# Values product of split float32 attention: high and low parts of one head in one matmul, quadrants summed by VectorE

## The edit

For later pairs the probabilities' high and low parts of one head stand side by side, 128 + 128 columns, and the values' high and low parts of one head side by side, 64 + 64 columns. One matmul for each head and half gives four quadrants: rows 0 to 63 and 64 to 127 by columns 0 to 127 and 128 to 255. For head 0 the rows are high, low, for head 1 low, high. ScalarE copies one quadrant of each head to the other head's rows in SBUF (`cross_x`); VectorE adds the quadrant high x high, then high x low (`sum_x`); the low x low quadrant is not used. ScalarE makes the high part from the sum (`high_x`), VectorE the low part (`low_x`).

```diff
             def split_v(j):
-                hi, lo = v_hi[:, j % 2, kept], v_lo[:, j % 2, kept]
+                hi, lo = v_stack[:, j % 2, kept, 0:4:3], v_stack[:, j % 2, kept, 1:3]
...
             def transpose_p(j):
                 elif j > AHEAD:
-                    pe.wait_ge(x_lo_done, 2 * (j - AHEAD))
+                    pe.wait_ge(x_summed, 4 * (j - AHEAD))
...
             def weighted_values(j):
-                dst = ps[:, o_bank(j), 0:2 * P]
-                for half in halves(j):
-                    c = slice(2 * half * P, 2 * (half + 1) * P)
-                    pe.matmul(dst, v_hi[:, s, half], pt_hi[:, s, c], start=half == halves(j)[0], stop=False)
-                    pe.matmul(dst, v_lo[:, s, half], pt_hi[:, s, c], start=False, stop=False)
-                    mm = pe.matmul(dst, v_hi[:, s, half], pt_lo[:, s, c], start=False, stop=half == halves(j)[-1])
+                for h in range(2):
+                    dst = ps[:, o_bank(j), h * W:(h + 1) * W]
+                    for half in halves(j):
+                        mm = pe.matmul(dst, v_stack[:, s, half, 2 * h:2 * h + 2].rearrange("p a d -> p (a d)"),
+                                       pt_stack[:, s, half, h].rearrange("p l c -> p (l c)"),
+                                       start=half == halves(j)[0], stop=half == halves(j)[-1])
                 mm.then_inc(o_ready, 1)
...
# ScalarE
             def split_p(j):
-                act.activation(pt_hi[:, j % 2, c], ps[:, p_bank(j), c], ACT.Copy).then_inc(pt_hi_done, 1)
+                act.activation(p_part(j, 0), p_bank_part(j), ACT.Copy).then_inc(pt_hi_done, 1)
...
-            def split_x(j):
-                i, hp = divmod(j, KD)
+            def cross_x(j):
                 act.wait_ge(o_ready, j + 1)
                 for h in range(2):
-                    r = slice(h * D, (h + 1) * D)
-                    act.activation(xT_hi[r, hp, i * P:(i + 1) * P], ps[r, o_bank(j), h * P:(h + 1) * P],
-                                   ACT.Copy).then_inc(x_hi_done, 1)
+                    r, other = (slice(a * D, (a + 1) * D) for a in (h, 1 - h))
+                    act.activation(x_all[r, 0], ps[other, o_bank(j), h * W:h * W + P], ACT.Copy).then_inc(x_crossed, 1)
+
+            def high_x(j):
+                i, hp = divmod(j, KD)
+                act.wait_ge(x_summed, 4 * (j - AHEAD + 1))
+                act.activation(xT_hi[:, hp, i * P:(i + 1) * P], x_all[:, 1], ACT.Copy).then_inc(x_hi_done, 1)
...
                 if attend and AHEAD < j <= PAIRS:
-                    split_x(j - 1)
+                    cross_x(j - 1)
...
                     inverse(n)
+                if attend and AHEAD < j <= PAIRS:
+                    high_x(j - 1)
                 if attend and AHEAD <= j + 1 < PAIRS:
                     high_k(j + 1)
...
# VectorE
             def low_p(j):
-                dve.tensor_tensor(pt_lo[:, j % 2, c], ps[:, p_bank(j), c], pt_hi[:, j % 2, c].bitcast(F32),
-                                  ALU.subtract).then_inc(pt_lo_done, 1)
+                dve.tensor_tensor(p_part(j, 1), p_bank_part(j), p_part(j, 0).bitcast(F32), ALU.subtract
+                                  ).then_inc(pt_lo_done, 1)
...
+            def sum_x(j):
+                if j > AHEAD:
+                    dve.wait_ge(x_lo_done, j - AHEAD)
+                dve.wait_ge(x_crossed, 2 * (j - AHEAD + 1))
+                for h in range(2):
+                    r = slice(h * D, (h + 1) * D)
+                    dve.tensor_tensor(x_all[r, 1], ps[r, o_bank(j), h * W:h * W + P], x_all[r, 0], ALU.add
+                                      ).then_inc(x_summed, 1)
+                for h in range(2):
+                    r = slice(h * D, (h + 1) * D)
+                    dve.wait_ge(x_summed, 4 * (j - AHEAD) + 2 + h)
+                    dve.tensor_tensor(x_all[r, 1], ps[r, o_bank(j), h * W + P:(h + 1) * W], x_all[r, 1], ALU.add
+                                      ).then_inc(x_summed, 1)
+
             def low_x(j):
                 i, hp = divmod(j, KD)
-                for h in range(2):
-                    r = slice(h * D, (h + 1) * D)
-                    tok = slice(i * P, (i + 1) * P)
-                    dve.wait_ge(x_hi_done, 2 * (j - AHEAD) + h + 1)
-                    dve.tensor_tensor(xT_lo[r, hp, tok], ps[r, o_bank(j), h * P:(h + 1) * P],
-                                      xT_hi[r, hp, tok].bitcast(F32), ALU.subtract).then_inc(x_lo_done, 1)
+                tok = slice(i * P, (i + 1) * P)
+                dve.wait_ge(x_hi_done, j - AHEAD + 1)
+                dve.tensor_tensor(xT_lo[:, hp, tok], x_all[:, 1], xT_hi[:, hp, tok].bitcast(F32), ALU.subtract
+                                  ).then_inc(x_lo_done, 1)
...
                 if attend and AHEAD < j <= PAIRS:
-                    low_x(j - 1)
+                    sum_x(j - 1)
                 if ends_block(n):
                     block_end(n, [2])
                 if attend and AHEAD <= j < PAIRS:
                     negated_scores(j)
                 if ends_block(n):
                     block_end(n, [3])
+                if attend and AHEAD < j <= PAIRS:
+                    low_x(j - 1)
                 if attend and AHEAD <= j + 1 < PAIRS:
                     low_k(j + 1)
                 if attend and AHEAD <= j < PAIRS:
                     inverse_sums(j)
```

More of the change, by code:

```diff
@@ L103, in attention_mlp_mlp @@
         q_stack = sb("q_stack", [P, 2, 2, P], F32R)
[L104 to L107, removed]
+        pt_stack = sb("pt_stack", [P, 2, 2, 2, 2, P], F32R)
+        v_stack = sb("v_stack", [P, 2, 2, 4, D], F32R)
         ident = sb("ident", [P, P], F32)
@@ L136, in attention_mlp_mlp, with p_part, p_bank_part @@
         x_all = cut(11264, 2, P)
+        def p_part(j, hl):
+            view = pt_stack[:, j % 2, halves(j)[0]:halves(j)[-1] + 1, :, hl]
+            return view[:, 0] if len(halves(j)) == 1 else view.rearrange("p s h c -> p (s h) c")
+        def p_bank_part(j):
+            cols = ps[:, p_bank(j), half_cols(j, 2 * P)]
+            return cols.rearrange("p (a c) -> p a c", c=P)
         raw = cut(4608, 2, 4, P)
@@ L201, in attention_mlp_mlp @@
         early_x_done = sem("early_x_done")
+        x_crossed = sem("x_crossed")
+        x_summed = sem("x_summed")
         x_hi_done = sem("x_hi_done")
@@ L429, in split_v @@
                 kept = half_cols(j, 1)
-                src = v_in[:, i % 2, kept, hp * P:(hp + 1) * P]
+                src = v_in[:, i % 2, kept, hp * P:(hp + 1) * P].rearrange("p s (h d) -> p s h d", h=2)
                 pool.wait_ge(v_in_s[i % 2], 16 * fills(i)[1])
@@ L614, in x_ready @@
                 else:
-                    pe.wait_ge(x_lo_done, 2 * (j - AHEAD + 1))
+                    pe.wait_ge(x_lo_done, j - AHEAD + 1)
             def h_bank(n):
@@ L783, in split_p @@
                     act.wait_ge(o_ready, j - 1)
-                c = half_cols(j, 2 * P)
-                act.activation(pt_hi[:, j % 2, c], ps[:, p_bank(j), c], ACT.Copy).then_inc(pt_hi_done, 1)
+                act.activation(p_part(j, 0), p_bank_part(j), ACT.Copy).then_inc(pt_hi_done, 1)
             def make_tables(hp):
```

## The program it belongs to

```python
scores = scale * np.matmul(q, k.transpose(0, 1, 3, 2)) + bias     # 2 x 8 heads x 768 x 64
scores = np.where(keep, scores, -1e9)
a = softmax(scores)
x = np.matmul(a, v).astype(np.float32)      # -> (1536 tokens, 512)
h = x @ w_in                                # 512 x 2048
x = np.maximum(0.01 * h, h) @ w_out         # 2048 x 512
h = x @ moe2_w_in
g = P(h) / (Q(h) + 1e-06)                   # polynomials in h, |h|, h*h
out = g @ moe2_w_out
```

## Where the time went without the edit

| | us |
|---|---|
| median of 3 runs | 643.18 (641.76 to 643.46) |
| profiled execution, its time | 641.62 |
| its span | 639.8 |
| TensorE matmul (PE) busy | 614.1 (96%) |
| VectorE (DVE) busy | 439.0 (69%) |
| ScalarE (ACT) busy | 363.6 (57%) |
| GpSimd (POOL) busy | 460.7 (72%) |

### Profiler output for the unedited kernel

How to read it: one execution, slowest core, us unless ns; L and a number is a source line. 1 busy time by engine, 2 the same in 40 slices (tenths; PEclk the granted TensorE clock), 3 DMA queues, 4 the chain that set the end, 5 groups by cost and what they waited for, 6 DMA issues and landing times.

```text
span 639.8 us, 9408 instructions
## 1 busy us (share of the span) xinstructions
PE 614.1 (96%) x2900; PEld 501.7 (78%) x2900; DVE 439.0 (69%) x966; ACT 363.6 (57%) x809; POOL 460.7 (72%) x598
## 2 busy tenths in 40 slices
PE   2898899999999999999999999999999999999996
PEld 1556688888878888888888888888888888888884
DVE  4673477667687776734222269888888888888885
ACT  3774355555566555623222267666676666866664
POOL 5675878888877888777766676777666767776652
PEclk9999799999999999999999999999999999999999
DMA  7765054741212121003333310000010000100001
GB/s 164 198 169 161 7 138 127 215 140 34 66 34 80 38 66 34 18 5 98 99 99 99 99 33 1 1 1 0 2 67 0 2 0 2 67 1 1 1 1 66
DMA packets 63575, 38.95 MB, mean 61 GB/s; under 512 B 8736, under 2 KB 57888, under 8 KB 63520
## 3 DMA queue, kind: packets, MB, share of 16 engines
q1 hardware_dynamic: 63520, 38.29, 20.8%
HBM read 34.08 MB, written 3.15 MB: 58 GB/s over the span
## 4 chain that ended last, share of the span: by engine, by line
PE 91%; DVE 4%; POOL 3%; issue 1%; ACT 1%; DMA 1%; SPq 0%; DVEq 0%; POOLq 0%
PE ps L649 41%; PE ps L680 39%; PE ps L580 3%; PE ps L564 2%; PE ps L592 2%; POOL arena L473 1%; PE ps L547 1%; PE ps L607 1%; PE ps L605 1%; PE ps L606 1%; DVE arena L1021 1%; DMA counts<-in_n_local_dram 1%; POOL wi_lo L453 0%; POOL arena L487 0%; DVE g_lo L1087 0%
## 5 line engine op out<-in xcount | busy, mean ns | idle before, releaser
L649 PE MATMUL ps<-xT_hi,wi_hi 128*128 128x512 f32 x384 | 151.0, 393 | 4.6 <-POOL wi_lo L453 3.1
L649 PE MATMUL ps<-xT_hi,wi_lo 128*128 128x512 f32 x384 | 153.4, 399 | 0.0
L649 PE MATMUL ps<-xT_lo,wi_hi 128*128 128x512 f32 x384 | 151.4, 394 | 0.0
L464 POOL TENSOR_TENSOR wo_lo<-w_raw,wo_hi 128x512 fp32r<-128x512 f32 x96 | 125.0, 1302 | 8.0
L453 POOL TENSOR_TENSOR wi_lo<-w_raw,wi_hi 128x512 fp32r<-128x512 f32 x96 | 124.3, 1295 | 7.9
L462 POOL TENSOR_SCALAR wo_hi<-w_raw 128x512 fp32r<-128x512 f32 x96 | 60.8, 633 | 52.9 <-PE ps L680 52.9
L448 POOL TENSOR_SCALAR wi_hi<-w_raw 128x512 fp32r<-128x512 f32 x96 | 59.6, 621 | 46.3 <-PE ps L649 44.2
L875 ACT ACTIVATE g_hi<-ps 128x512 fp32r<-128x512 f32 x96 | 57.8, 602 | 54.3 <-DVE ps L1081 46.4
L1087 DVE TENSOR_TENSOR g_lo<-ps,g_hi 128x512 fp32r<-128x512 f32 x96 | 66.0, 687 | 33.0 <-ACT g_hi L875 32.6
L649 PEld LDWEIGHTS ps<-xT_hi,wi_hi 128*128 128x128 f32 x384 | 72.7, 189 | 20.0 <-POOL wi_lo L453 3.5
L649 PEld LDWEIGHTS ps<-xT_lo,wi_hi 128*128 128x128 f32 x384 | 72.7, 189 | 14.3
(11 more groups left out here) (81 smaller groups left out, 1134.2 us busy)
## 6 DMA issues: line engine op xcount, KB each, us to landing
w_raw<-in_moe_w_in_dram SPq DMA_DIRECT2D x32, 256.0 KB, 2.9
w_raw<-in_moe_w_out_dram SPq DMA_DIRECT2D x32, 256.0 KB, 3.2
arena<-in_k_dram SPq DMA_DIRECT2D x60, 64.0 KB, 2.4
arena<-in_q_dram SPq DMA_DIRECT2D x56, 64.0 KB, 2.3
arena<-in_v_dram SPq DMA_DIRECT2D x12, 256.0 KB, 3.8
out_dram<-arena SPq DMA_DIRECT2D x12, 256.0 KB, 2.1
arena<-in_v_dram SPq DMA_DIRECT2D x10, 192.0 KB, 3.1
arena<-in_k_dram SPq DMA_DIRECT2D x4, 448.0 KB, 5.4
```

Source lines behind the costliest of these rows:

```text
L464: pool.tensor_tensor(wo_lo[:, n % 2], src, wo_hi[:, n % 2].bitcast(F32), ALU.subtract).then_inc(wo_lo_done, 1)
L649: mm = pe.matmul(dst, ws[:, n % 2, w], xs[:, kd, tok], start=i == 0, stop=i == 3 * KD - 1)
```

## Measured

Change in run time: +3.2%.

| | before | changed |
|---|---|---|
| median, us | 643.04 | 662.84 (661.83 to 665.6) |
| ratio, 95% interval | | 1.0321 (1.0293 to 1.0349) |
| profiled span, us | 639.8 | 661.7 |

A forecast was written before the change was run, and what follows sets the result against it. TensorE was taken as the limit in the pairs' stage; stalls at the transposes, less the matmuls saved, lose near 0.8 us for 24 pairs and 0.3 for 4, about +20 us. Forecast 661 us, range 646 to 670.

The forecast's parts named there:

- The net loss: Later pairs: TensorE's stall less 0.24 us got back, near 0.8 us for each of 24 pairs, 0.3 for 4 short ones.
- Its sum of about +20 us: Whole kernel: the net losses of 24 full and 4 short pairs together, about +20 us.
- TensorE's saving: Values product: one matmul of 0.12 us fewer per half, 52 in all, about 6.2 us off.
- The slack of 0.2 us: Before the change: last scaling ends near 194.7 us, TensorE wants the transposes at 194.9, only about 0.2 us spare.
- The delay of 1.1 us: After the values product: sums and high part make all behind, up to the scaling, come some 1.1 us later.
- the stall of 0.9 to 1.1 us: Each pair's transposes: TensorE waits about 0.9 to 1.1 us for the later scaling.
- The way of the delay: Values to next transposes: sums precede VectorE's masked scores; ScalarE, in order, waits for them before the keys; 1.1 us later.
- The strongest way to the other side: Sums and high part fit ScalarE's and VectorE's waits, 52 matmuls come off whole: 637 us; faster by over 0.3% had 0.12.

## Afterwards

### Why the prediction was right

It forecast 661 us, slower with a chance of 0.83; the kernel took 662.84 us, 1.0321 times the time before. The net loss was put near 0.8 us for a pair with two halves and 0.3 for a short one; a full step became 0.78 us longer (7.89 us instead of 7.11) and a short one 0.42 (6.95 instead of 6.53). Its sum of about +20 us gives 663 us; why it named 661 isn't said. The terms of the sum held; the way by which the delay comes about was told only by half, as said below.

**The cause.** Each later pair's values must now be put together from quadrants by ScalarE (a copy) and VectorE (four sums), and VectorE does this in program order ahead of the next pair's masked scores. The scaled probabilities, which TensorE transposes in the next step, come 1.1 us later behind the values product, 4.8 instead of 3.7 us. There were only some 0.2 us of slack, so TensorE stalls at each of 27 transposes, 0.9 us in a full step and 23.5 us in all. Shown on the chip: with the packed matmuls alone, and the cross quadrants left unread, the kernel took 637.14 us; the copy, the sums and the moved high and low parts cost the 25.7 us from there to 662.84. With just the second pair of sums left out it took 646.32 us, so two sums of 0.29 us a pair are worth 16.5 us. With ScalarE's stop behind the sums taken away instead, by moving the high and low parts of x, it still took 659.53 us, and the exponentials waited for VectorE's masked scores.

**TensorE's saving** was put at 0.12 us for each of 52 matmuls, 6.2 us. The packed matmuls alone gave 5.5 us (4.2 to 7.3) against 642.63 us, the median of ten more runs of the kernel before; one wasted matmul for each half put back into the changed kernel cost 4.9 us. Right in kind, and in size as far as these runs tell. With a faster TensorE the transposes' weight loads wait for the scaling more often even without any sums, 16 times in place of 4.

**The slack of 0.2 us** was read from one step: the last scaling would end near 194.7 us and TensorE would be there at 194.9. In most other full steps of the kernel before it is the same: the last scaling ends 0.17 to 0.22 us ahead of the transposes. Some 0.05 us of that is the handover, which stays when TensorE stalls. At the short pairs it was 0.74 us. This term decided the sign. Against TensorE's 96% busy share, which suggests that only its work counts, the line of single instructions in a step said that another chain was almost as long.

**The delay of 1.1 us and the stall of 0.9 to 1.1 us** came out as 1.1 and 0.90 us in a full step. They could be had beforehand since the new instructions have counterparts in the trace of before: sums of 64x128 out of PSUM were priced by the old 64x128 subtractions, 0.30 us each with their gaps, and took 1.29 us together. The Trainium skill, Perfetto Trace Analysis, section Optimizing Scalar/DVE Operations, says that a VectorE operation carries a fixed access overhead, larger on PSUM than on SBUF, and that larger operations can raise throughput if the engine is saturated. The trace agrees on the fixed part: VectorE's subtraction from PSUM took 0.69 us for 512 columns and 0.42 for 256, which leaves, as an estimate, some 0.15 us for none, and a sum of 128 columns took 0.29. That PSUM costs more doesn't show here: the low part of x, with both inputs from SBUF, took 0.286 us for 128 columns. Nor was VectorE saturated, at 70% busy in this stage before; the sums cost because of their place in the chain.

**The way of the delay** was told by half. The prediction saw that the sums stand ahead of VectorE's masked scores, but reckoned the delay through ScalarE alone: its stop for the high part holds up the keys and the exponentials, and all behind them. That stop exists (21.1 us of waits in the stage), but with the high part moved behind the exponentials and the low part behind the reciprocals the kernel still took 659.53 us. VectorE's own line, sums, masked scores, low parts, reciprocals, is as long: in the changed kernel it reaches the first reciprocal step at 204.75 us, and ScalarE's first exponential with its row sum ends at 204.69. Two chains that share the sums at their head gave the same number, so the sum held though only one of its two ways had been reckoned. That the other was no longer is luck.

**The strongest way to the other side**, that the added work fits into idle time of VectorE and ScalarE and the kernel takes 637 us, failed because the idle time lay in the wrong place. VectorE was idle 30% of this stage before, 57 us, but 25.3 us of it lay in wait for ScalarE's read of the pair's values, ahead of where the sums can start, and 18.0 us in wait for a high part of the MLP, behind the reciprocals. Between the pair's values and the masked scores it had no gap to fill: 0.61 us of low parts, 0.12 us of pause, then the masked scores.

What stays open is the split of the remaining 9.2 us between the packed matmuls alone (637.14) and the kernel with one pair of sums (646.32): crossing copy, first sums and the moved high and low parts were not taken apart. Whether another order of VectorE's pieces would hide the sums was not tried.

### What to carry to other kernels

Before work is moved off a saturated engine, follow one step of the loop that it closes (here: values product, its reading out of PSUM, masked scores, scaling, transposes, next values product) and measure its slack there; busy shares don't show it. Here there were 0.2 us of slack a step, and beyond it what was put into the in-order line of an engine with 30% idle time, ahead of work on the chain, cost its whole length in every step. If two chains share the new work at their head, taking one of them away gives back little: shorten the shared part.

### What the runs showed of the hardware

ScalarE's copy from PSUM rows 64 to 127 into SBUF rows 0 to 63, and the reverse, took as long in the changed kernel as the read into the same rows in the kernel before: 0.273 against 0.272 us for 64x128 (means of 56).

The low part of x, two inputs from SBUF, took 0.286 us (median) in its place in the changed kernel and 0.471 us where it was moved beside GpSimd's scaling; the scaling's mean went from 477 to 499 ns. The Trainium skill, SBUF — State Buffer, section SBUF: two separate sides, says that VectorE and GpSimd share a pair of SBUF ports and that a VectorE operation with two SBUF inputs blocks, or is blocked by, a GpSimd operation that reads SBUF. The trace agrees that both get longer when they meet; that the ports are the reason is the skill's account, and no run here took them apart.
